# Separate semaphores for the moves of q and k parts and for the moves of bit rows

**Profile.** How to read it: one execution, slowest core, us unless ns; L and a number is a source line. 1 busy time by engine, 2 the same in 40 slices (tenths; PEclk the granted TensorE clock), 3 DMA queues, 4 the chain that set the end, 5 groups by cost and what they waited for, 6 DMA issues and landing times.

```text
span 761.0 us, 12637 instructions
## 1 busy us (share of the span) xinstructions
PE 727.1 (96%) x3996; PEld 647.1 (85%) x3996; DVE 407.8 (54%) x787; ACT 344.3 (45%) x728; POOL 172.5 (23%) x198
## 2 busy tenths in 40 slices
PE   7789999999899999999999999999999999999998
PEld 6677887878787877988888888988899899898997
DVE  2698989898989886556364654522321131113111
ACT  1578787888878787433242344323111111112110
POOL 2243524252442577000000036426000000000000
PEclk9699999999999999999999999999999999999999
DMA  5685555445464520000001013203120020001001
GB/s 127 135 194 135 126 140 128 116 113 118 111 141 113 107 61 1 0 1 1 6 0 60 0 61 119 80 26 109 42 84 0 1 83 0 0 0 42 1 1 41
DMA packets 58352, 49.95 MB, mean 66 GB/s; under 512 B 33872, under 2 KB 48720, under 8 KB 57296
## 3 DMA queue, kind: packets, MB, share of 16 engines
q1 hardware_dynamic: 58320, 49.53, 25.8%
HBM read 23.57 MB, written 3.15 MB: 35 GB/s over the span
## 4 chain that ended last, share of the span: by engine, by line
PE 82%; DVE 4%; SPq 4%; issue 3%; DMA 3%; ACT 2%; ACTq 0%; POOL 0%; DVEq 0%; POOLq 0%
PE psum L595 74%; PE psum L611 7%; SPq L324 4%; DMA chunks<-bits 3%; DVE chunks L1101 2%; DVE row_min L1127 1%; ACT chunks L909 1%; PE psum L775 1%; PE psum L678 1%; ACT x L928 1%; ACT oT L901 1%; ACT chunks L901 0%; DVE denom L1146 0%; DVE exp_args L1134 0%; DVE res L1340 0%
## 5 line engine op out<-in xcount | busy, mean ns | idle before, releaser
L595 PE MATMUL psum<-chunks 128*128 128x512 f32 (+4 forms) x1200 | 254.4, 360 | 3.9 <-ACT x L928 2.7
L595 PEld LDWEIGHTS psum<-chunks 128*128 128x128 f32 (+1 forms) x1200 | 214.0, 190 | 28.5 <-ACT x L928 3.6
L1322 DVE SCALAR_TENSOR_TENSOR al<-psum,ah 128x384 fp32r<-128x384 f32 x64 | 35.7, 558 | 201.2 <-ACT ah L1079 201.2
L595 PE MATMUL psum<-uTh,chunks 128*128 128x384 f32 x512 | 141.6, 339 | 0.0
L1101 DVE TENSOR_TENSOR chunks<-psum,chunks 128x384 fp32r<-128x384 f32 x240 | 128.8, 552 | 14.4 <-ACT chunks L901 12.5
L1079 ACT ACTIVATE ah<-psum 128x384 fp32r<-128x384 f32 x64 | 31.5, 492 | 221.2 <-PE psum L595 221.2
L595 PE MATMUL psum<-chunks,v_split 128*128 128x384 f32 x384 | 113.4, 377 | 12.5 <-ACT oT L901 8.7
L595 PE MATMUL psum<-chunks,ah 128*128 128x512 f32 x384 | 121.9, 399 | 0.0
L611 PE MATMUL psum<-ident,x 128*128 128x128 f32 x672 | 110.2, 280 | 6.5 <-DVE chunks L1109 3.8
L462 POOL TENSOR_TENSOR chunks<-raw,chunks 128x512 f32 (+4 forms) x48 | 67.3, 1426 | 183.1 <-ACT chunks L901 181.7
L928 ACT ACTIVATE x<-psum,exp_args 128x768 f32<-128x768 f32 x96 | 96.4, 1004 | 25.2 <-DVE exp_args L1134 25.1
(11 more groups left out here) (79 smaller groups left out, 585.7 us busy)
## 6 DMA issues: line engine op xcount, KB each, us to landing
chunks<-chunks SPq DMA_DIRECT2D x16, 576.0 KB
raw<-in_moe_w_ch_dram SPq DMA_DIRECT2D x32, 256.0 KB, 2.9
chunks<-chunks SPq DMA_DIRECT2D x16, 384.0 KB
x<-in_q_dram SPq DMA_DIRECT2D x16, 192.0 KB, 2.9
x<-in_k_dram SPq DMA_DIRECT2D x16, 192.0 KB, 3.8
vn<-in_v_dram SPq DMA_DIRECT2D x16, 192.0 KB, 3.6
chunks<-chunks SPq DMA_DIRECT2D x16, 192.0 KB
out_dram<-res SPq DMA_DIRECT2D x12, 256.0 KB, 2.1
```

What stands on the lines that cost most here:

```text
L595: return nc.tensor.matmul(dst, a, b, start=start, stop=stop)
L1322: nc.vector.scalar_tensor_tensor(out=al[:, f % 2, :], in0=bank(f % 2, HALF), scalar=0.0, in1=ah[:, f % 2, :].bitcast(F32), op0=ALU.max, op ...
```

**Starting point.**

| what | value |
|---|---|
| time, median of 3 | 763.52 us (762.34 to 763.69) |
| the profiled execution | 762.74 us, its span 761.0 us |
| PE busy | 727.1 us (96%) |
| PE weight loads busy | 647.1 us (85%) |
| DVE busy | 407.8 us (54%) |
| ACT busy | 344.3 us (45%) |
| POOL busy | 172.5 us (23%) |
| one round of attention, 119.60 to 154.20 us | 34.60 us; PE 32.07, DVE 31.28, ACT 28.05, POOL 13.50 busy |
| chain that ended last | PE 82%; SPq 4%, DMA 3% |
| granted TensorE clock, mean | 0.989 |

**Computes.**

```python
# q, k, v: (2, 8, 768, 64), proj: (64, 6)
q_bits = (einsum('bhsd,dk->bhsk', q, proj) > 0)
k_bits = (einsum('bhsd,dk->bhsk', k, proj) > 0)
mask = q_bucket[:, :, :, None] == k_bucket[:, :, None, :]   # bucket = sum(bits * 2**i)
scores = where(mask, q @ k.T / sqrt(64), -1e9)
attn = exp(scores - max(scores))
out = (attn / (sum(attn) + 1e-9)) @ v
# then: x -> _moe_ref (mix with the row before, relu^2, sigmoid gate) -> _moe2_ref (rank-32 mix, relu MLP)
```

**Patch.** The semaphore `qk_ready[h]` becomes two: `parts_moved[h]` counts the three moves of parts (48 a pair), `bits_moved[h]` the two moves of bit rows (32 a pair). The score tiles and the first mix of the next stage wait for both, one wait each. `prep_high` waits for the parts alone, `bit_rows` for the bit rows alone. Order, number and size of the moves are as they were.

```diff
--- before.py
+++ after.py
@@ -184,7 +184,8 @@
         prep_lo = sem("prep_lo")
         bits_ready = sem("bits_ready")
         bits_done = sem("bits_done")
-        qk_ready = [sem(f"qk_ready{h}") for h in range(2)]
+        parts_moved = [sem(f"parts_moved{h}") for h in range(2)]
+        bits_moved = [sem(f"bits_moved{h}") for h in range(2)]
         s_ready = sem("s_ready")
         min_done = sem("min_done")
         args_done = sem("args_done")
@@ -271,7 +272,8 @@
         SCORES_AHEAD = 5
         LAG = 3
         PREPARED = 2
-        COPIES = 5 * 16
+        PARTS = 3 * 16
+        BITS = 2 * 16
 
 
 
@@ -359,18 +361,17 @@
                     if not first:
                         wait(sp, s_ready, NQ * (p - 1) + 6 * (h + 1))
                     rows = slice(64 * h, 64 * h + 64)
-                    done = qk_ready[h]
                     for dst, src in (
                             (qk[h][0:64, 0:3, :], qk_split[rows, 0:3, :]),
                             (qk[h][64:128, 1:4:2, :], qk_split[rows, 1:4:2, :]),
                             (qk[h][0:64, QHL, :], qk_split[rows, 0, :])):
-                        move(dst, src).then_inc(done, 16)
+                        move(dst, src).then_inc(parts_moved[h], 16)
                     if h == 0:
                         wait(sp, bits_done, 2 * (p + 1))
                     for dst, src in (
                             (qk[h][64:KB, QHB, :], bits[32 * h:32 * h + BR, :]),
                             (qk[h][64:KB, KLB, :], bits[64 + 32 * h:64 + 32 * h + BR, :])):
-                        move(dst, src).then_inc(done, 16)
+                        move(dst, src).then_inc(bits_moved[h], 16)
 
             def step(p, last=False):
                 if not last:
@@ -523,7 +524,8 @@
                     pool.wait_ge(mu_done, 1)
                     pool.wait_ge(xt_copied, PAIRS)
                     for h in range(2):
-                        pool.wait_ge(qk_ready[h], COPIES * PAIRS)
+                        pool.wait_ge(parts_moved[h], PARTS * PAIRS)
+                        pool.wait_ge(bits_moved[h], BITS * PAIRS)
                 out, now = xf[:, d % 2, :], vn[0][:].rearrange("p t n -> p (t n)")
                 src = xT_blocks[:, d, :]
                 wait(pool, mixed_lo, d - 1)
@@ -633,7 +635,8 @@
                 s = NQ * p + n
                 wait(pe, exp_done, s - 1)
                 if t == 0:
-                    pe.wait_ge(qk_ready[h], COPIES * (p + n // NQ + 1))
+                    pe.wait_ge(parts_moved[h], PARTS * (p + n // NQ + 1))
+                    pe.wait_ge(bits_moved[h], BITS * (p + n // NQ + 1))
                 rows = slice(P * t, P * t + P)
                 for qs, ks, start in (((QHL, KHH, True)), ((QHB, KLB, False))):
                     kr = P if start else KB
@@ -904,8 +907,8 @@
             def prep_high(p, i, src):
                 act.wait_ge(prep_ready, 4 * p + i + 1)
                 if i == 0:
-                    wait(act, qk_ready[0], COPIES * p)
-                    wait(act, qk_ready[1], COPIES * p)
+                    wait(act, parts_moved[0], PARTS * p)
+                    wait(act, parts_moved[1], PARTS * p)
                 nc.scalar.activation(qk_split[:, i // 2, HALF * (i % 2):HALF * (i % 2 + 1)], bank(src, HALF), ACT.Copy,
                                      scale=-SCALE if i < 2 else 1.0).then_inc(prep_hi, 1)
 
@@ -1116,8 +1119,8 @@
 
                 dve.wait_ge(bits_ready, 2 * p + i + 1)
                 if i == 0:
-                    wait(dve, qk_ready[0], COPIES * p)
-                    wait(dve, qk_ready[1], COPIES * p)
+                    wait(dve, bits_moved[0], BITS * p)
+                    wait(dve, bits_moved[1], BITS * p)
                 nc.vector.tensor_scalar(bits[:, HALF * i:HALF * (i + 1)], bank(src, HALF), bit_limit[:], bit_value[:],
                                         ALU.is_le, ALU.mult).then_inc(bits_done, 1)
 
```

**After the run.** Run time stayed within half a per cent, down by 0.29%.

The changed kernel took 760.66 us (median of 9 runs, 760.18 to 761.48); the kernel before, in the same comparison, 762.66 us (9 runs, 762.30 to 763.69). The ratio is 0.9971 with a 95% interval of 0.9962 to 0.9981: about 2.0 us or 0.3% faster.

A forecast was written before the change was run, and what follows sets the result against it. The prediction took TensorE to set the pace of attention rounds, standing still when a feeding engine is late. 763.5 us less 1.0 us over six rounds, with nothing for additional waits, gave 762.5 us, range 760.7 to 763.9 us.

The forecast's parts named there:

- The wait that shrinks: In attention, ScalarE's wait for bit rows ahead of the next pair's first high part: that part about 1 us earlier.
- VectorE stands between ScalarE and TensorE: In attention, exp_args and the weights' low part keep VectorE busy until 130.15 us, whatever ScalarE does.
- The gain of one round: Six attention rounds gain 0.15 to 0.2 us each through the low part of q: about 1.0 us, 1.2 us at most.
- The starting point: Time of the whole kernel before the change, taken as 763.5 us.
- The additional waits of TensorE: Two more waits a pair, 16 in all, mostly hidden behind queued matmuls: nothing; at worst 5.6 us; chance of slower 0.07.
- The larger gain that was named and not believed: Both TensorE stops, 0.31 and 0.17 us, vanish in six attention rounds: 2.9 us, 760.6 us; over 0.2% faster, chance 0.3.

**Why the prediction had the direction and the path right and the size too small.**

**The cause of the gain.** The changed kernel is 2.0 us faster (762.66 to 760.66 us, ratio 0.9971, 0.9962 to 0.9981) because ScalarE may write the first high part of the next pair before the bit rows of the pair before have landed. With that one wait made to cover the bit rows again, and the rest of the change kept, the kernel took 763.31 us beside 763.55 us before, ratio 0.9997 (0.9988 to 1.0006).

**The wait that shrinks: in kind right, in size too large.** The prediction had the high part begin about 1 us earlier. It begins 0.57 us earlier against TensorE's work (0.75 to 0.18 us behind the start of the score matmuls of the step), since the parts land only that much ahead of the bit rows (the wait in this round fell from 1.43 to 0.86 us). ScalarE's wait went from 8.9 to 5.2 us in six rounds. This error cost nothing: with half as much to move for the second head ScalarE had no wait left at all, and the ratio was again 0.9971 (0.9959 to 0.9982).

**VectorE stands between ScalarE and TensorE: right.** The prediction said that VectorE is busy by itself with exp_args (an instruction of 0.99 us that prepares the exponentials) and the weights' low part, so that TensorE's stop of 0.31 us ahead of the transposes wouldn't change. It is 0.31 us in both timelines. In the kernel before, cutting GpSimd's subtraction beside exp_args from 64 to 2 columns a tile brought VectorE's 0.99 us down to 0.19 us and won nothing that can be measured (763.11 beside 763.55 us), as the gate on the bit rows held the low part of q anyway. In the changed kernel the same cut gave 759.40 us, 1.6 us below the changed kernel by the ratios. The later of two conditions counts: either ScalarE's high part, or VectorE's own queue. The Trainium skill, SBUF — State Buffer, section "Who interferes with whom", says that a VectorE instruction with two SBUF inputs contends with a GpSimd instruction that reads SBUF. The trace agrees: in the changed kernel exp_args, with two SBUF inputs, ran from 127.85 to 128.84 us and GpSimd's subtraction from 127.81 to 128.83 us.

**The gain of one round: the step that failed.** The mechanism was right, and the size of this term wasn't. The prediction took 0.15 to 0.2 us a round, from VectorE's idle of 0.16 us ahead of the low part of q and TensorE's idle of 0.17 us behind it, and called 1.2 us, VectorE's idle in all six rounds, the most that this route can give. The round that it read gained 0.29 us, and three things were missing:
- An idle time counts from the recorded end of the instruction in front. Back to back, the low part of q starts before that end: 128.77 + 0.55 = 129.32 us, and it began at 129.23 us. So the loss was the 0.16 us of idle and the 0.09 us of overlap that it prevented: the distance from the start of the weights' low part to the start of the low part of q fell from 0.70 to 0.46 us, by 0.24 us. On TensorE, the distance from the transposes to the values matmuls fell from 1.02 to 0.76 us. The Trainium skill, VectorE: DVE Perf Modes, section "The DRAIN you can't avoid", says that the next instruction starts when the flush of the one in front is over, and one that is not held earlier. The 0.09 us ahead of the recorded end agree with the latter.
- A step further on, the distance between two values matmuls, at whose end TensorE waits for ScalarE's copy of oT, shrank from 1.20 to 1.17 us.
- The first of the six rounds wasn't like the one that was read: the high part began 0.94 us behind the scores and not 0.75 us, VectorE waited 0.36 us for it, TensorE's stop was 0.37 us, and 0.51 us were won.

Over the six rounds, VectorE's 1.2 us of waits, six times 0.09 us of overlap and six times 0.03 us further on make about 1.9 us, where 1.0 us was forecast and 1.2 us was called the most. Read from TensorE's rows, 0.51 us in the first round and 0.32 us in the mean of the five others make 2.1 us, the difference of the two spans.

**The starting point.** The forecast of 762.5 us took off from 763.5 us, the median of three runs. In the comparison, with nine runs between 762.30 and 763.69 us, the kernel before took 762.66 us. Of the 1.8 us between 762.5 and 760.66 us, about 0.9 us is this, and about 1.0 us the size of the gain.

**The additional waits of TensorE: right to give them nothing.** Stops for issue are 2.8 us, 8 times, in both traces, and the kernel with all of them and the old gate took 763.31 us beside 763.55 us.

**The larger gain that was named and not believed.** It had both stops of TensorE vanish, 0.31 and 0.17 us, in all six rounds, 2.9 us or 760.6 us. The time came out there, 760.66 us, by another way and by luck: the first stop stayed, and the second was worth more than its idle time.

**What to carry to other kernels.**

Count moves by what each reader needs: an engine that overwrites a buffer has to wait for the moves out of that buffer and not for later ones out of another that happen to share its semaphore. To price such a wait, don't add up idle times: follow it to the engine that sets the pace, and take start-to-start distances there, compared with the same pair of instructions where nothing waits, in every round and not in one. Where a second condition (here GpSimd holding up VectorE) arrives at nearly the same moment, relaxing one alone can give little or nothing, and relaxing both more than the sum. Here the short GpSimd subtraction alone gave nothing clear of noise (0.4 us), the change alone 2.2 us in the same comparison, and both together 4.2 us (763.55 less 759.40).

**What the runs showed of the hardware.**

A VectorE instruction on 2 elements a partition took 0.99 us where a GpSimd subtraction of 384 elements ran, and ended with it; beside one of 12 elements it took 0.19 us. In both cases GpSimd had begun 0.04 us ahead. Where a GpSimd instruction of 0.60 us began 0.03 us behind it, the same VectorE instruction took 0.16 us (the kernel before, 126.56 and 126.59 us). VectorE's next instruction can start about 0.09 us before the recorded end of the one in front, so a recorded idle time of 0.16 us stood for a loss of 0.24 us.
